# Three fused token stages on one core: pair 1's h in other PSUM banks, another rotation of the polynomial buffers, a later first gate tile and other spare products at the seam

### What does this kernel compute?

```python
# 6016 tokens; q, k, v: 6016 x 256; w_in 256 x 2048; w_out 2048 x 256; w_gate, w_val 256 x 1536; w_out2 1536 x 256
qn = q / (norm(q, axis=1) + 1e-6);  kn = k / (norm(k, axis=1) + 1e-6)
a = softmax(kn.T @ qn / tau);       x = v @ a                      # attention over channels, 256 x 256
h = x @ w_in
g = (a0 + a1*h + a2*h**2 + a3*h**3) / (1 + |b0|*|h| + |b1|*h**2 + 1e-6)
y = g @ w_out
out = (sigmoid(y @ w_gate) * (y @ w_val)) @ w_out2
```

### What does the change do?

Five edits, all in block 0 and in the first slots of block 1.

- Pair 1's h goes to acc_y's banks (first_h). Pair 2's products then wait for horner2 of pair 0 alone and pair 1's for none. Raw y of pair 0, which overwrites these banks, gets a wait for horner2 of pair 1. In ACT's and DVE's first_slot, every ps_h becomes h; the diff shows one place of each.
- first_poly is e2, poly[0], poly[1], indexed by (j + 2) % 3: pair 7 has e2, pair 6 poly[1], pair 5 poly[0]. ACT's polynomials of pairs 8 and 9 wait for the g of three pairs before.
- HEAD_1 makes no tile in slot 1 and tiles 0 and 1 in slot 2, after pair 10's h; from slot 3 on it is as before. The wait for y_lo moves along.
- PE's wait for w_lo_ready moves from the start of slot 1 to slot 2, after pair 10's h.
- Spare products: 3 instead of 8 at the end of block 0; in block 1's slot 1 there are 7 ahead of raw y 7 and 3 behind it.

```diff
--- before.py
+++ after.py
@@ -50,7 +50,7 @@
...
     HEAD = {3: (0, 1), 4: (2, None), 5: (3, 4), 6: (5, None), 7: (6, 7)}
-    HEAD_1 = {**{j: (None, j - 1) for j in range(1, PAIRS - 1)}, PAIRS - 1: (6, 7)}
+    HEAD_1 = {2: (0, 1), **{j: (None, j - 1) for j in range(3, PAIRS - 1)}, PAIRS - 1: (6, 7)}
@@ -74,7 +74,7 @@
...
     COEF_SPREAD_BEFORE = 9
-    FIRST_SPARES, SOFTMAX_SPARES, SEAM_SPARES = 5, 8, 8
+    FIRST_SPARES, SOFTMAX_SPARES, SEAM_SPARES = 5, 8, 7
@@ -132,7 +132,7 @@
...
         e2 = region(8 * PW, (2, TB))
-        first_poly = poly + [e2]
+        first_poly = [e2] + poly
@@ -167,6 +167,7 @@
...
         ps_h = ps[:, 4:6, 0:TB]
+        first_h = [ps_h, acc_y] + [ps_h] * (PAIRS - 2)
@@ -482,19 +483,19 @@
...
-                p = first_poly[j % 3]
+                p, h = first_poly[(j + 2) % 3], first_h[j]
...
                     wait_count(act, g_ready, j - 2)
-                    nc.scalar.activation(p, ps_h, ACT.Identity, scale=neg_a[:, 3:4], bias=neg_a[:, 2:3])
+                    nc.scalar.activation(p, h, ACT.Identity, scale=neg_a[:, 3:4], bias=neg_a[:, 2:3])
                     act.wait_ge(quad_ready, j)
-                    nc.scalar.activation(ab, ps_h, ACT.Abs).then_inc(h_read, 1)
+                    nc.scalar.activation(ab, h, ACT.Abs).then_inc(h_read, 1)
@@ -527,7 +528,7 @@
...
                         act.wait_ge(h_done, now + 1)
-                        wait_count(act, g_ready, now + (-1))
+                        act.wait_ge(g_ready, now - 2 if is_block(i, 1) and j < 2 else now + (-1))
@@ -679,7 +680,7 @@
...
-                n, p = pair % 2, first_poly[pair % 3]
+                n, p = pair % 2, first_poly[(pair + 2) % 3]
@@ -692,27 +693,27 @@
...
                 nc.vector.scalar_tensor_tensor(out=g[pair % 2], in0=quad[pair % 2], scalar=-2.0,
-                                               in1=first_poly[pair % 3], op0=ALU.add,
+                                               in1=first_poly[(pair + 2) % 3], op0=ALU.add,
...
             def first_slot(j):
-                p = first_poly[j % 3]
+                p, h = first_poly[(j + 2) % 3], first_h[j]
...
                     dve.wait_ge(h_read, j + 1)
-                    nc.vector.tensor_tensor(p, p, ps_h, ALU.mult).then_inc(horner1, 1)
+                    nc.vector.tensor_tensor(p, p, h, ALU.mult).then_inc(horner1, 1)
                     dve.wait_ge(horner1, j + 1)
-                    nc.vector.scalar_tensor_tensor(out=p, in0=p, scalar=neg_a[:, 1:2], in1=ps_h,
+                    nc.vector.scalar_tensor_tensor(out=p, in0=p, scalar=neg_a[:, 1:2], in1=h,
@@ -859,13 +860,16 @@
...
                     pe.wait_ge(v_lo_ready, i + 1)
-                if j > 0 or not is_block(i, 0):
+                h = first_h[j] if is_block(i, 0) else ps_h
+                if not is_block(i, 0) or j > 2:
                     pe.wait_ge(horner2, pair)
+                elif j == 2:
+                    pe.wait_ge(horner2, 1)
...
                         pe.wait_ge(m_lo_ready, sum(lo < f.stop for _, lo, _ in M_TILES))
-                    last = product3(ps_h[:, x, :], [((m_hi[:, c, f], m_lo[:, c, f]), (v_hi[:, c, :], v_lo[:, c, :]))
+                    last = product3(h[:, x, :], [((m_hi[:, c, f], m_lo[:, c, f]), (v_hi[:, c, :], v_lo[:, c, :]))
@@ -891,6 +895,8 @@
...
                 pe.wait_ge(g_ready, pair + 1)
+                if pair == 0:
+                    pe.wait_ge(horner2, 2)
@@ -929,8 +935,6 @@
...
                 for j, now, late, old, gone, early, second, left in slots(i, first, carry, head, tail):
-                    if is_block(i, 1) and j == 1:
-                        pe.wait_ge(w_lo_ready, len(chunks))
@@ -938,11 +942,15 @@
...
                         m_tile(n_m)
+                    if is_block(i, 1) and j == 1:
+                        spare_products(SEAM_SPARES, ps_spare_m)
...
                         add_raw_y(old)
-                    if is_block(i, 0) and j == PAIRS - 1:
-                        spare_products(SEAM_SPARES, ps_spare_m)
-                    if j == y_split_at(i) + (y_split_at(i) == 2) and head:
+                    if is_block(i, 0) and j == PAIRS - 1 or is_block(i, 1) and j == 1:
+                        spare_products(SEAM_SPARES // 2, ps_spare_m)
+                    if is_block(i, 1) and j == 2:
+                        pe.wait_ge(w_lo_ready, len(chunks))
+                    if j == y_split_at(i) + 1 and head:
```

More of the change, by code:

```diff
@@ L488, in first_slot @@
                         act.wait_ge(done, 1)
-                        nc.scalar.activation(p[:, x, :], ps_h[:, x, :], ACT.Identity, scale=neg_a[:, 3:4],
+                        nc.scalar.activation(p[:, x, :], h[:, x, :], ACT.Identity, scale=neg_a[:, 3:4],
                                              bias=neg_a[:, 2:3])
-                        nc.scalar.activation(ab[:, x, :], ps_h[:, x, :], ACT.Abs).then_inc(read, 1)
+                        nc.scalar.activation(ab[:, x, :], h[:, x, :], ACT.Abs).then_inc(read, 1)
                 else:
@@ L694, in first_quotient @@
                 nc.vector.scalar_tensor_tensor(out=g[pair % 2], in0=quad[pair % 2], scalar=-2.0,
-                                               in1=first_poly[pair % 3], op0=ALU.add,
+                                               in1=first_poly[(pair + 2) % 3], op0=ALU.add,
                                                op1=ALU.mult).then_inc(g_ready, 1)
             def first_slot(j):
-                p = first_poly[j % 3]
+                p, h = first_poly[(j + 2) % 3], first_h[j]
                 if j == 0:
                     dve.wait_ge(h_half_read, 1)
-                    nc.vector.tensor_tensor(p[:, 0, :], p[:, 0, :], ps_h[:, 0, :], ALU.mult).then_inc(half_horner1, 1)
+                    nc.vector.tensor_tensor(p[:, 0, :], p[:, 0, :], h[:, 0, :], ALU.mult).then_inc(half_horner1, 1)
                     dve.wait_ge(half_horner1, 1)
                     nc.vector.scalar_tensor_tensor(out=p[:, 0, :], in0=p[:, 0, :], scalar=neg_a[:, 1:2],
-                                                   in1=ps_h[:, 0, :], op0=ALU.add, op1=ALU.mult)
+                                                   in1=h[:, 0, :], op0=ALU.add, op1=ALU.mult)
                     dve.wait_ge(h_read, 1)
-                    nc.vector.tensor_tensor(p[:, 1, :], p[:, 1, :], ps_h[:, 1, :], ALU.mult).then_inc(horner1, 1)
+                    nc.vector.tensor_tensor(p[:, 1, :], p[:, 1, :], h[:, 1, :], ALU.mult).then_inc(horner1, 1)
                     dve.wait_ge(horner1, 1)
                     nc.vector.scalar_tensor_tensor(out=p[:, 1, :], in0=p[:, 1, :], scalar=neg_a[:, 1:2],
-                                                   in1=ps_h[:, 1, :], op0=ALU.add, op1=ALU.mult).then_inc(horner2, 1)
+                                                   in1=h[:, 1, :], op0=ALU.add, op1=ALU.mult).then_inc(horner2, 1)
                 else:
                     dve.wait_ge(h_read, j + 1)
-                    nc.vector.tensor_tensor(p, p, ps_h, ALU.mult).then_inc(horner1, 1)
+                    nc.vector.tensor_tensor(p, p, h, ALU.mult).then_inc(horner1, 1)
                     dve.wait_ge(horner1, j + 1)
-                    nc.vector.scalar_tensor_tensor(out=p, in0=p, scalar=neg_a[:, 1:2], in1=ps_h,
+                    nc.vector.scalar_tensor_tensor(out=p, in0=p, scalar=neg_a[:, 1:2], in1=h,
                                                    op0=ALU.add, op1=ALU.mult).then_inc(horner2, 1)
```

### What did one profiled run look like?

How to read it: one execution, slowest core, us unless ns; L and a number is a source line. 1 busy time by engine, 2 the same in 40 slices (tenths; PEclk the granted TensorE clock), 3 DMA queues, 4 the chain that set the end, 5 groups by cost and what they waited for, 6 DMA issues and landing times.

```text
span 1214.9 us, 19568 instructions
## 1 busy us (share of the span) xinstructions
PE 1195.7 (98%) x6794; PEld 1169.3 (96%) x6794; DVE 1068.7 (88%) x1373; ACT 882.5 (73%) x1267; POOL 250.4 (21%) x147
## 2 busy tenths in 40 slices
PE   9997999999999999999999999999999999999998
PEld 8865899999999999999999999999999999999998
DVE  7799899998998989899898999899899999989843
ACT  6887778777776867777776777778677677868632
POOL 0432122212121212121121221122122121212110
PEclk9999999999999999999999999999999999999999
DMA  9820000000000000000000000000000000000000
GB/s 366 296 65 13 1 13 15 1 13 13 13 13 13 13 10 3 13 13 13 13 13 13 0 13 13 13 13 13 13 13 0 13 13 13 13 0 13 0 14 13
DMA packets 15868, 33.83 MB, mean 28 GB/s; under 512 B 1383, under 2 KB 6247, under 8 KB 15847
## 3 DMA queue, kind: packets, MB, share of 16 engines
q1 hardware_dynamic: 14982, 32.51, 7.5%
q10 hardware_dynamic: 864, 1.05, 0.3%
HBM read 27.39 MB, written 6.16 MB: 28 GB/s over the span
## 4 chain that ended last, share of the span: by engine, by line
PE 91%; DVE 6%; ACT 1%; issue 1%; DMA 0%; ACTq 0%; DVEq 0%
PE ps L802 17%; PE ps L800 17%; PE ps L801 17%; PE ps L884 7%; PE ps L885 7%; PE ps L886 7%; PE ps L918 5%; PE ps L920 5%; PE ps L919 5%; PE ps L843 3%; DVE work L758 1%; DMA kq<-in_q 0%; DVE work L776 0%; PE ps L896 0%; DVE work L687 0%
## 5 line engine op out<-in xcount | busy, mean ns | idle before, releaser
L387 POOL TENSOR_TENSOR g_parts<-work,g_parts 128x752 fp32r<-128x752 f32 x120 | 218.8, 1823 | 832.7 <-ACT g_parts L541 832.7
L531 ACT ACTIVATE work<-ps,neg_a 128x752 f32<-128x752 f32 x120 | 117.7, 981 | 150.4 <-PE ps L802 85.9
L800 PE MATMUL ps<-v_hi,m_hi 128*128 128x376 f32 x512 | 173.4, 339 | 4.6 <-DVE work L764 2.1
L802 PE MATMUL ps<-v_hi,m_lo 128*128 128x376 f32 x512 | 171.7, 335 | 0.0
L801 PE MATMUL ps<-v_lo,m_hi 128*128 128x376 f32 x512 | 170.6, 333 | 0.0
L884 PE MATMUL ps<-g_parts,w_hi 128*128 128x376 f32 x480 | 160.6, 335 | 0.0
L885 PE MATMUL ps<-g_parts,w_hi 128*128 128x376 f32 x480 | 160.1, 334 | 0.0
L886 PE MATMUL ps<-g_parts,w_lo 128*128 128x376 f32 x480 | 159.4, 332 | 0.0
L651 DVE TENSOR_TENSOR work<-work,ps 128x376 f32<-128x376 f32 x192 | 103.7, 540 | 53.0 <-PE ps L802 40.1
L758 DVE TENSOR_TENSOR work<-work,ps 128x752 f32<-128x752 f32 x120 | 112.0, 934 | 41.4 <-ACT work L534 39.8
L567 ACT ACTIVATE work<-work,consts 128x752 f32<-128x752 int32 x120 | 110.2, 919 | 41.9 <-DVE work L776 41.9
(11 more groups left out here) (123 smaller groups left out, 2865.6 us busy)
## 6 DMA issues: line engine op xcount, KB each, us to landing
work<-in_v SPq DMA_DIRECT2D x16, 376.0 KB, 3.0
out<-work SPq DMA_DIRECT2D x15, 376.0 KB, 2.3
kq<-in_k SPq DMA_DIRECT2D x9, 512.0 KB, 13.5
kq<-in_q SPq DMA_DIRECT2D x9, 512.0 KB, 14.7
before<-in_moe_w_out SPq DMA_DIRECT2D x5, 512.0 KB, 12.6
before<-in_moe_w_in SPq DMA_DIRECT2D x8, 256.0 KB, 8.0
before<-in_moe_w_gate SPq DMA_DIRECT2D x2, 512.0 KB, 9.7
before<-in_moe_w_val SPq DMA_DIRECT2D x2, 512.0 KB, 6.7
```

Source lines behind the costliest of these rows:

```text
L387: nc.gpsimd.tensor_tensor(g_lo[n], g[n], as_f32(g_hi[n]), ALU.subtract).then_inc(g_lo_ready, 1)
L531: nc.scalar.activation(poly[n], ps_h, ACT.Identity, scale=neg_a[:, 3:4], bias=neg_a[:, 2:3])
L800: nc.tensor.matmul(dst, l_hi, r_hi, start=(n == 0), stop=False)
L802: last = nc.tensor.matmul(dst, l_lo, r_hi, start=False, stop=(n == len(parts) - 1))
```

### What were the times without the change?

| | |
|---|---|
| median of 3 timed runs | 1215.49 us (1215.48 to 1217.22) |
| the profiled execution | 1216.75 us, of which the span from first to last instruction is 1214.9 |
| PE busy | 1195.7 us (98%), 6794 matmuls |
| DVE busy | 1068.7 us (88%) |
| ACT busy | 882.5 us (73%) |
| POOL busy | 250.4 us (21%) |
| mean granted clock of PE | 0.998 |

### Faster or slower?

The edit hardly moved the run time (-0.32%).

| | before | after |
|---|---|---|
| median of 7 timed runs | 1215.7 us (1214.62 to 1217.49) | 1211.8 us (1211.3 to 1213.05) |
| ratio after to before | | 0.9968, 95% interval 0.9957 to 0.998 |
| profiled execution, and its span from first to last instruction | 1216.75, 1214.9 us | 1212.42, 1210.0 us |
| mean granted clock in it | 0.998 | 1.0 |

A forecast was written before the change was run, and what follows sets the result against it. It took DVE to set the pace ahead of 170 us. Gains of 0.9 in block 0, 1.39 ahead of pair 8, 0.73 and 1.92, less 0.1, made about 5.0: 1216.75 - 5.0 = 1211.7 us, range 1210.1 to 1213.7.

The forecast's parts named there:

- Bound and place: TensorE is full from 170 us, so gains lie ahead; in block 1's later slots they count only if DVE gets them.
- PE's 0.34 us per slot: Block 1, slots after pair 11: PE has about 0.34 us less work per slot than DVE, making up 0.8 over four.
- Part 1: Block 0, pair 1's h in y's banks: pair 2 starts earlier, DVE's slot 2 gains 0.94 to 1.10, 0.9 us carried.
- shifts whole: Block 0 after slot 2: every slot is a loop through DVE, raw y, h and ACT, carrying 0.9 us to slot 7.
- Part 2: Seam of blocks 0 and 1, polynomial buffers offset: DVE's first step on pair 8 at 107.33 instead of 109.62, 2.29 us.
- price of 0.4: Seam: v_lo, contending with POOL's subtraction, takes 1.33 us; at the plain 0.93 to 0.94 the sum would be 0.4 better.
- Part 3: Block 1, w_lo wait and first tile one pair later: slot after pair 10 at 129.25 or 128.95 instead of 134.11.
- Against the median: Whole kernel: 1.5 us of the profiled run are the clock's; only 3.8 us are won against the median 1215.49.
- merely runs 1.26 long: Alternative for the profiled run against the timed median: the changed kernel's median would come to 1210.5, the low end.
- The clock rival: The clock falls in PE's new gap ahead of tile 1, costing 0.7 to 1.4 us: 1212.4 to 1213.1; chance 0.24.
- the slots behind give back about 0.3 each: After a clock fall in the new gap: later slots each recover about 0.3 of PE's 1.5 us delay on pair 11.
- The other rivals: Part 1 swallowed, 1212.6, or with the clock 1213.9 (0.09); late sigmoid holding DVE, 1214 (0.09); clock falling at three spares, 1217 (0.04).

The follow-up runs named there:

- e1: Changed kernel with pair 1's h back in ps_h: pair 8 and pair 10 0.71 us later, another 1.33 behind a clock fall; ratio to before 0.9974.
- e10: Changed kernel with nine spare products in the gap before tile 1 and POOL's subtractions released by ACT's polynomial: median 1210.09 us, ratio to before 0.9951.
- b1: Kernel before, with nine spare products between raw y 7 and tile 0: 1152.16 us to the end instead of 1153.70; timed ratio 0.9996.
- e2: Changed kernel with the polynomial buffers indexed as before: pair 8 1.33 us later, the end 1.27 later; ratio to before 0.9982.
- e3: Changed kernel with tile 0 and the w_lo wait back in slot 1, behind raw y 7: end 1.68 us later; ratio to before 0.9974.
- e4: Changed kernel with the w_lo wait back ahead of pair 9: 0.04 us at pair 10, 1.41 behind a clock fall; ratio to before 0.997.
- e5: Changed kernel with the spare products as before: pair 10 0.48 us later, another 1.38 behind a clock fall; ratio to before 0.9977.
- e8: Changed kernel with block 0's raw y one slot later: end after 1148.27 us against 1148.40, median 1212.25 us.

### Why was the prediction right, and where a term was off?

**Bound and place** held: all of the gain lies between 64 and 137 us, and DVE is what carried it. Most of it is in waits that the earlier trace rows named; about 0.7 us came from two splits that no longer met POOL's subtraction. PE was busy 8.00 of 8.00 us between 137 and 145: it was catching up, as the step on PE's 0.34 us per slot had it, and its next wait is that of 158.43. It didn't set the pace. From 129 to 160 us DVE waited for nothing, before and after, and its slots took 7.3 to 7.6 us (7.5 before).

**Part 1** was sized 0.9 and is 0.71 (e1). DVE's slot 2 gained a little more than its bound of 1.10, 1.18 us on the common scale (68.27 against 69.05, 0.40 between the zeros). But pair 3's products gained 0.76 where 0.85 was said; raw y 0 waited for L695, as the prediction had it, 0.27 us. The loop of block 0 has two strands: DVE's first step gained 1.18, 1.08 and 1.04 us in slots 2, 4 and 6, but 0.75, 0.75 and 0.72 in slots 3, 5 and 7, and slot 7 passes the gain on. That every slot "shifts whole" was right for each strand only.

**Part 2:** 2.29 until pair 8, measured 2.04 (48.42 - 46.38), nearly all of the difference being part 1's 0.2. h at the seam was released by v_lo, not by spares (0.34 us of wait), and v_lo kept its 1.33. With POOL out of the way (e10) v_lo takes 0.93, so the prediction's price of 0.4 was right. That agrees with the rule which the prediction cites from the Trainium skill (SBUF — State Buffer, Who interferes with whom).

**Part 3:** pair 9 at 110.01 without a wait; pair 10 at 117.72; the sigmoid's end at 124.28 and DVE's wait for it 0.16; L745 at 129.36. With 0.40 taken off that is 128.96, the lower of the two sums given. That it fits to 0.01 is luck, as two errors cancelled: pair 10's first step came 0.2 late (122.82 on before's scale, against 122.6), because pair 8's did, and the split of tile 0 (L674) took 0.54 instead of 1.07, 0.2 more than the 0.3 allowed for it. The spares were covered more barely than was said: the seven ended at 113.98 and raw y 7's g at 114.02, the three left PE 0.18 us of wait ahead of pair 10, where 0.3 and 0.7 had been reckoned. Total at that row 5.15 us; the forecast was 4.86 to 5.16. At the end 5.30; the span shows 4.9 of it, since this execution's loading was 0.40 longer, and the execution's time 4.33, since 2.42 us of it lie outside the span instead of 1.85.

**Against the median.** The split of the sum into 3.8 us of moves and 1.5 of clock is confirmed by b1: its distance to the end, 1152.16, less after's 1148.40 is 3.76, and a fall in the kernel before cost 1.5. e1, e2 and e3 give 3.65 of the 3.76. That the profile "merely runs 1.26 long", the low end of the range, was wrong. That the median, 1211.8, lies within 0.1 of the forecast is closer than the reckoning can claim: the forecast was made for the profiled execution, which took 1212.42, and the loading phase moves single executions by more than that.

**The clock rival** was priced at 0.7 to 1.4 us, with 1.1 in its sum. A fall in the new gap costs 1.3 to 1.4 (1.33, 1.41 and 1.38 in e1, e4 and e5), the upper end, since the step "the slots behind give back about 0.3 each" failed: DVE itself had lost the time (0.80 at pair 11, 0.69 more by the next slot, in e4, 0.57 of it in the split beside POOL), and DVE has no slack there. The chance of 0.24 stands beside 4 of 13 executions after, and 8 of 10 in e1, which has the same gap. The other rivals did not happen: no transfer swallowed part 1, ACT reached the sigmoid at 123.80 (123.40 on before's scale, against 123.1, which cost DVE 0.16 us of wait instead of 0.1), and the clock was full from 98 to 121 us with three spares.

### What carries over to other kernels?

Fix a common row ahead of the change before reading tenths: here the loading phase alone moved every later row by up to about 1.2 us, and with a zero the parts added up to within 0.2 us of the whole. Look too whether an edit reaches ahead of that row, as e10's did. Where runs of one kernel fall into groups, look for a gap in TensorE's work (here 1.9 to 2.3 us) and at the granted clock behind it, and fill or break it with work that waits for nothing. When a helper engine's instruction meets one of the bound engine on SBUF, move its release into a stretch in which the bound engine reads PSUM or waits. And before an accumulation is moved behind a wait, ask who waits for the buffer it reads (e8).

### What did the runs show of the hardware?

A PE gap of 1.9 to 2.3 us was followed by the lower clock in four profiles (before, e1, e4, e5: 1.86, 2.21, 2.27 and 2.25 us) and not in three (after, after run again, e2: 2.24, 2.23 and 2.12 us). The spans and clocks of the executions show the same within one program. The cost was 1.3 to 1.5 us, all of it kept to the end, since DVE had no slack behind it. A VectorE instruction on two SBUF inputs met by a GpSimd subtraction ended 0.79 us after that one (104.16 and 103.37 before; v_lo); released the other way round, GpSimd took 2.83 us for 2.38 (e10). VectorE instructions with one input in PSUM took their usual 0.94 to 1.00 us beside it.
